# Reordering copies, weight loads and product sums in a kernel of windowed attention and two MLPs

### What is the reference?

```python
# q, k, v: (4, 8, 576, 64) float32; w_in (512, 2048), w_out (2048, 512), two pairs of them
scores = q @ k.transpose(0, 1, 3, 2) / 8
mask = (rel >= 0) & (rel < 128)              # rel = query position - key position
scores = where(mask, scores - slope[head] * abs(rel), -1e9)
attn = exp(scores - scores.max(-1)) / sum
x = (attn @ v).transpose(0, 2, 1, 3).reshape(2304, 512)
h = maximum(x @ w_in1, 0);  x = (h * h) @ w_out1
h = x @ w_in2;              out = (h * cos(h)) @ w_out2
```

### What was edited?

Five edits: one more matmul on zeros at the start; the loads of w_out strips 5 and 4 are issued in the iteration of step 1 of the sync list, in front of the saving of comb(2) and the loads of raw(4), instead of behind them in that of step 2; ScalarE copies fill 0 of pair 0 after two exponents of round 2 instead of after five (later rounds stay); in steps 1 and 2 `c12_sum` stands in front of `lo_g(n, 0)` and `lo_g(n, 1)`; and in the steps of the second MLP with j == 1 `c21_sum` stands in front of `make_g(n, 0)` and `c12_sum` in front of the turn of quarter 1.

```diff
-WARM = 2
+WARM = 3
@@ sync list
-                if n >= 2:
+                if n == 1:
+                    load_wout(5)
+                    load_wout(4)
+                elif n > 2:
                     load_wout(2 * n + 1)
...
-                if n >= 2:
+                if n > 2:
                     load_wout(2 * n)
@@ ScalarE, attention rounds
-                for u in ORDER[0:5]:
-                    exponent(s, u)
-                if s >= 2:
-                    copy_pt(s - 2, 0)
-                for u in ORDER[5:]:
+                for n, u in enumerate(ORDER):
+                    if s >= 2 and n == (2 if s == 2 else 5):
+                        copy_pt(s - 2, 0)
                     exponent(s, u)
@@ VectorE, first_step
                 make_g(n, 2)
+                if n <= 2:
+                    c12_sum(n)
                 lo_g(n, 0)
                 lo_g(n, 1)
-                c12_sum(n)
+                if n > 2:
+                    c12_sum(n)
                 make_g(n, 3)
@@ VectorE, second_step
                 if n < ALL:
+                    if j == 1:
+                        c21_sum(n)
                     make_g(n, 0)
-                    c21_sum(n)
+                    if j != 1:
+                        c21_sum(n)
                 if n > FRESH:
                     lo_g(n - 1, 3)
                 if n < ALL:
                     lo_g(n, 0)
+                    if j == 1:
+                        c12_sum(n)
                     turn_high(n, 1)
                     turn_low(n, 1)
-                    c12_sum(n)
+                    if j != 1:
+                        c12_sum(n)
                     turn_high(n, 2)
```

### What did one profiled run look like?

One profiled execution on the slowest core, in us unless ns is written; L12 is line 12 of the kernel. 1 busy time (PEld: TensorE's weight loads), 2 busy tenths in 40 slices (PEclk: granted clock), 3 DMA queues, 4 the chain that ended last, 5 costly groups with the idle time before them and its releaser, 6 DMA issues.

```text
span 861.4 us, 16166 instructions
## 1 busy us (share of the span) xinstructions
PE 847.0 (98%) x5844; PEld 766.3 (89%) x5844; DVE 650.0 (75%) x1455; ACT 525.9 (61%) x1145; POOL 79.3 (9%) x174
## 2 busy tenths in 40 slices
PE   6999999999999999999999999999999999999997
PEld 5888998999999999999999989899888898888896
DVE  6999978787687676696776777777877777767664
ACT  8999444342353333344333887777888877777774
POOL 7679500000000000000000000000000000000000
PEclk9999999999999999999999999999999999999999
DMA  7776725646588678678768555555565555665522
GB/s 241 229 245 185 271 97 194 229 163 244 211 293 303 247 281 312 248 247 317 282 239 296 185 194 177 168 195 196 193 224 195 190 177 183 219 231 165 193 74 74
DMA packets 72046, 185.34 MB, mean 215 GB/s; under 512 B 7200, under 2 KB 19488, under 8 KB 69920
## 3 DMA queue, kind: packets, MB, share of 16 engines
q1 hardware_dynamic: 71104, 183.23, 62.3%
q10 hardware_dynamic: 864, 1.08, 0.4%
HBM read 141.82 MB, written 42.47 MB: 214 GB/s over the span
## 4 chain that ended last, share of the span: by engine, by line
PE 91%; DVE 3%; ACT 2%; DMA 1%; issue 1%; POOL 0%; DVEq 0%
PE psum L692 39%; PE psum L726 22%; PE psum L731 15%; PE psum L733 8%; PE psum L630 4%; PE psum L588 3%; PE psum L533 2%; DMA wout_raw<-w_out 1%; DVE probs L1100 1%; DVE g_lo L1281 1%; DVE hidden_sum L1227 0%; PE psum L542 0%; ACT probs L820 0%; DMA k_raw<-k_t 0%; ACT xt_hi L881 0%
## 5 line engine op out<-in xcount | busy, mean ns | idle before, releaser
L692 PE MATMUL psum<-xt_hi,comb 128*128 128x384 f32 x1344 | 396.0, 337 | 2.5 <-DVE hidden_sum L1227 2.4
L692 PEld LDWEIGHTS psum<-xt_hi,comb 128*128 128x128 f32 x1344 | 247.4, 188 | 18.2 <-issue 4.1
L726 PE MATMUL psum<-wout,g_hi 128*128 128x512 f32 x576 | 180.2, 394 | 0.3 <-DVE g_lo L1281 0.3
L731 PE MATMUL psum<-g_hi,wout 128*128 128x512 f32 x384 | 149.8, 393 | 0.0
L921 ACT ACTIVATE g_hi<-work 128x384 fp32r<-128x384 f32 x192 | 97.2, 517 | 81.4 <-DVE work L1276 41.5
L1281 DVE TENSOR_TENSOR g_lo<-work,g_hi 128x384 fp32r<-128x384 f32 x192 | 102.4, 552 | 58.3 <-ACT g_hi L921 56.8
L692 PE MATMUL psum<-x_lo,comb 128*128 128x384 f32 x384 | 129.0, 336 | 0.0
L726 PEld LDWEIGHTS psum<-wout,g_hi 128*128 128x128 f32 x576 | 106.0, 188 | 12.7 <-issue 0.7
L726 PE MATMUL psum<-wout,g_lo 128*128 128x512 f32 x288 | 113.9, 396 | 0.0
L733 PE MATMUL psum<-g_hi,wout 128*128 128x256 f32 x384 | 107.9, 281 | 0.0
L692 PE MATMUL psum<-xt_lo,comb 128*128 128x384 f32 x288 | 96.8, 336 | 0.0
(11 more groups left out here) (94 smaller groups left out, 1279.6 us busy)
## 6 DMA issues: line engine op xcount, KB each, us to landing
comb<-comb SPq DMA_DIRECT2D x80, 768.0 KB, 4.9
wout<-wout SPq DMA_DIRECT2D x48, 512.0 KB, 4.9
comb<-comb SPq DMA_DIRECT2D x8, 1792.0 KB, 7.0
comb<-kept SPq DMA_DIRECT2D x8, 1792.0 KB, 6.8
wout_raw<-w_out SPq DMA_DIRECT2D x48, 256.0 KB, 6.0
comb<-comb SPq DMA_DIRECT2D x40, 256.0 KB, 3.1
v_raw<-v SPq DMA_DIRECT2D x16, 512.0 KB, 3.5
raw<-w_in SPq DMA_DIRECT2D x32, 256.0 KB, 7.1
```

Of the source, the lines that this page charges most:

```text
L692: last = pe.matmul(psum[:, H_BANK + i % 2, 0:NH], wi, mi[:, k, :], start=first, stop=True, skip_group_check=True)
L726: last = pe.matmul(psum[:, Y_BANK + c, :], g[:, r, tok], w, start=start and m == 0, stop=True, skip_group_check=True)
L731: pe.matmul(psum[:, Y_BANK + c, :], wi[:, w], g[:, r, 0:512], start=start and m == 0, stop=True, skip_group_check=True)
```

### What were the times without the change?

| What | Value |
|---|---|
| median of 3 runs | 865.48 us (864.41 to 866.35) |
| profiled execution, time | 863.54 us |
| profiled execution, span | 861.4 us, granted clock 0.998 |
| TensorE matmul busy | 847.0 us (98%) |
| VectorE busy | 650.0 us (75%) |
| ScalarE busy | 525.9 us (61%) |
| GpSimd busy | 79.3 us (9%) |
| TensorE busy in 0 to 20 us | 13.21 us |
| TensorE busy in 20 to 100 us | 79.83 of 80 us |
| TensorE busy in 123 to 140 us | 15.56 of 17 us |
| TensorE busy in 156 to 484 us | 328.00 of 328 us |

### Did it help?

Run time went down by 0.53%.

The kernel after takes 860.79 us (median of 5 runs, 860.11 to 861.11) against 865.46 us before (median of 5, 864.32 to 866.35). The ratio is 0.9947 with a 95% interval of 0.9933 to 0.9962: 4.7 us faster.

A forecast was written before the change was run, and what follows sets the result against it. TensorE was taken as the bound, busy 847.0 of 861.4 us, so only its gaps could be won. Joins 2.2 us plus start 0.4 us, less 0.2 us for delays, gave 865.48 - 2.4 = 863.1 us, range 861.9 to 864.7.

The forecast's parts named there:

- the joins: Joins of MLP steps: TensorE waits four times for hidden sums, 2.4 us together; 2.2 us of it counted as won.
- The joins of steps 1 and 2: First MLP: the 1.32 us wait ahead of step 3 closes; the wait at step 2 shrinks, within 0.9 us for three waits.
- the earlier load of the w_out strips: Before step 3: ScalarE stood 1.82 us before a late strip; loading it earlier helps close the 1.32 us gap, not priced alone.
- The joins at changes of block: Second MLP: sums move up by at least one VectorE operation; with step 2, 0.9 of 1.1 us counted as won.
- the term of 0.4 us: Round 2 of attention: ScalarE's copy ends over 1 us earlier, three fifths of 0.74 us of transposes move into the 2.17 us gap.
- The warm-up: Kernel start: a third matmul may start the first scores up to 0.5 us later but run them faster; counted as nothing.
- delayed low parts and turns: Steps with moved sums: work put behind the sums is delayed; 0.2 us taken off the gain.
- the strongest way to the other side: Longer warm-up holds back first scores; delayed low parts and turns open new TensorE waits: 866.0 us; chance of slower 0.03.

### Why was the prediction wrong?

The direction was right and the size too small: 2.4 us were forecast and 4.7 us measured. The main cause of the measured gain is that TensorE waits less for VectorE's sums at joins of MLP steps (3.0 us in the traces).

Two steps of the prediction failed. The larger one: the forecast priced the gap of 2.17 us in round 2 of the attention by its idle time alone (0.4 us of it to be won) and subtracted that from a median of 865.48 us, so it put at nothing the stretch at half the clock that follows this gap in about half of the executions and costs 1.6 us. The smaller one: the joins were put at 2.2 us, the idle time of matmul rows, and measured 3.0 us. In the profiled executions, where the clock stayed up in both, the start of the MLPs moved by only 0.07 us (89.08 to 89.01 us). So 4.7 - 3.0 - 0.1 = 1.6 us of the gain of the medians are in neither. About 0.4 us of them lie outside of the span (the times of the profiled executions differ by 3.4 us, their spans by 3.0). The rest, about 1.2 us, is near to what one drop of the clock costs, and three of the five timed runs before lie at 865.46 us or more, where runs with a drop lie. That these three had the drop is inferred, since none of the five has a trace. How many of five runs have it is a matter of chance, so part of the 4.7 us is chance as well; in two later comparisons the kernel after was 4.0 and 4.3 us below before.

**The joins of steps 1 and 2: right.** The forecast was that the wait of 1.32 us ahead of step 3 closes with the last sum in front of two low parts. With that move alone in steps 1 and 2, the MLP stretch, from the first product of the hidden layer to the end of the last matmul, shrank from 767.72 to 765.83 us, 1.9 us. Kernels whose MLPs are as before show 767.30 to 768.03 us for this stretch, so the gain is clear of their scatter. The forecast gave the earlier load of the w_out strips a share in this. Alone it left the time where it was (ratio 1.000, 0.999 to 1.001) and the longest wait at 0.9 us. With the sum moved alone, the waits for hidden sums fell from 2.4 to 0.5 us although ScalarE still waited 1.46 us for the strip in that trace: the sum in front passes by ScalarE's delay, whatever its cause.

**The joins at changes of block: the term was mis-sized.** The forecast took their price from the idle time of matmul rows, which had 0.20 and 0.24 us at two of the three joins and nothing at the third. With only these sums moved the stretch fell by about 1.0 us (1.5 us by its trace, less 0.5 us by which other stalls were shorter in it), and all edits of the MLPs together take 764.70 us, 3.0 us less than before, against 2.2 us in the forecast. The weight loads ahead of the joins had told more: in the kernel before they stand idle for 0.61, 0.65 and 0.34 us there. The first of the three joins:

```profile
496.74 0.19 PEld L692 LDWEIGHTS psum<-xt_hi,comb 128*128 128x128 f32 x1 [0.61 <-issue]
496.77 0.42 PE L692 MATMUL psum<-xt_hi,comb 128*128 128x384 f32 x1 [0.20 <-DVE hidden_sum L1227]
```

The rows of their waits in the stretch behind 480 us show it too (us in total, times, longest; the kernel before):

```profile
PEld psum L692 <- issue: 1.6, 3, 0.7
PEld psum L726 <- issue: 0.7, 1, 0.7
```

In the kernel after only the second is left:

```profile
PEld psum L729 <- issue: 0.7, 1, 0.7
```

The page of the profile says that the ends of matmuls are modelled. By the Trainium skill ("Perfetto Trace Analysis", Tensor Engine Instruction) the end that is reported for a matmul is worked out from its size and is not observed; the trace agrees, since 1.6 us of idle weight loads had 0.4 us of idle matmul rows beside them. The idle weight loads are no exact price either. Over the whole MLP stretch the idle time of these weight loads fell by 3.5 us (4.5 to 1.0 us) and that of the matmul rows by 2.4 us (2.4 us to none), and the measured 3.0 us lie between the two.

**The start: the term of 0.4 us missed a second effect.** The forecast split the gap of 2.17 us in round 2 and counted three fifths of five transposes. The split came as forecast, into 0.91 and 0.67 us, and won 0.4 us there; the longer warm-up, counted as nothing, took 0.2 us of it back, and at the first product of the hidden layer 0.07 us were left. But a gap can cost more than the wait. In the profile that was read, the granted clock stayed at 1.00 behind it. A second profile of the unchanged kernel shows it at 0.50 (1.2 GHz) for 3.4 us, and from the scores of round 3 to the first product of the hidden layer it took 1.6 us longer. Four matmuls on zeros put into the gap, which move nothing in the chain of waits, made the kernel before 1.5 us faster (863.73 against 865.26 us, ratio 0.9984, 0.9975 to 0.9992). With the gap widened to 3.43 us the low clock lasted 6.9 us and the kernel took 867.13 us against 864.29 us. In four groups of experiments 51 of 104 runs of the kernel before took 864.8 us or more, where the drop puts them (the upper group); of the kernel after, 4 of 16 took 862 us or more, which is its upper group. With a share near one half, a few runs decide on which side of the two groups a median falls, and it can move by most of the 1.6 us. The share fell to 2 of 16 where the gap was split and nothing was added to the warm-up. With the copy of fill 0 put back in the kernel after, the median rose from 860.49 to 861.69 us, and 4 of 8 runs were at 862 us or more against 1 of 5, which are too few to tell the two kernels' shares apart.

By the Trainium skill ("TensorE: Matmul & The Clock Gate", What's actually happening), the gate watches activity on a clock of its own that doesn't start with the kernel, so one program can meet it differently from run to run. The traces fit this, as the same kernel kept its clock behind the same 2.17 us in one execution and lost it in another, but none of them shows what decided it.

**The sign that was overlooked.** The profiled execution of before took 863.54 us and the three timed ones 864.41 to 866.35 us. The forecast subtracted gaps of this one trace from a median that lies 1.9 us above it, as though both had the same parts. The profiled executions of before and after differ by 3.4 us.

**The warm-up: counted as nothing, and not settled.** The third matmul took 0.85 us and delayed the first scores by 0.2 us. Alone it made the kernel before faster (863.65 against 865.26 us, ratio 0.9985, 0.9974 to 0.9995), with 3 of 12 runs in the upper group. With the gap of 2.17 us left whole and all other edits in, 4 of 8 were in it: 7 of 20 together, against 7 of 27 where the third matmul and the split gap stand together. Taking it out of the kernel after gave 860.70 against 860.49 us. Whether it makes the drop rarer stays open.

**The costs and the way to a slower kernel.** The forecast took off 0.2 us for delayed low parts and turns and named new waits in the changed steps, up to 866.0 us, as the strongest way to the other side. No trace of the kernel after shows such a wait: of its waits in the MLPs 0.3 us are left, and these stood there before.

**What doesn't add up to the last tenth.** Taken by the medians, 3.0 us of the MLPs and 1.2 to 1.6 us of attention make 4.2 to 4.6 us, while the comparisons gave 4.7, 4.0 and 4.3 us. The runs of one kernel without a drop still spread by about 1 us, of which the time that the first scores take (1.77 to 2.66 us in the traces) may be a part.

### What carries over to other kernels?

Compare the profiled execution's own time with the timed ones before a gap is priced: if it is off their range, what tells them apart is part of the sum. A gap of TensorE of about 2 us can cost its length and a stretch at half the clock behind it, in some executions only, so look at the granted clock of several executions, and fill a gap that can't be closed with matmuls on zeros (none of 11 runs of the kernel before in the upper group, against 17 of 29 without them), or split it. At a join, read the idle time of the weight loads beside that of the matmuls as the two ends of a range, and put the sum that frees a PSUM bank in front of work that nobody waits for yet.

### What was not expected of the hardware?

The granted clock fell to 0.50 behind 2.17 us without matmuls in a kernel whose TensorE is 98% busy, and even behind gaps of 0.91 and 0.67 us in one execution of the kernel after. The low stretch lasted 3.4 us in all six traces that show a drop behind gaps of this size, and 6.9 us behind a gap of 3.43 us. Useless matmuls in a gap (1.89 us of them) made a kernel faster by 1.5 us. And the scores of the first round took 1.77 to 2.66 us for the same 32 records, against 1.42 us in a later round at full clock, from one execution to the next.
